# First MLP, chunk 0: its input is split on GpSimd during the last attention pair, two of its blocks stand inside that pair, and TensorE's MLP chunks are written out

## The chip, the cores and the metric

The kernel runs on one core of a Trainium2 chip. A core has TensorE (PE: matmuls), VectorE (DVE), ScalarE (ACT), GpSimd (POOL) and SyncE (SP, which here issues the DMAs). Each engine runs its own program in order, and they meet only at semaphores. The metric is the device time of one execution in microseconds (us), as the median of the runs shown.

## What is computed

A gated attention over 4 x 8 = 32 heads, then two MLPs over its 2304 token rows of width 512:

```python
scores = where(causal, -1e9, scale * q @ k.T + cum[:, None] - cum[None, :])
attn = softmax(scores); x = attn @ v           # 32 heads of 576 x 64
h = x @ w_in; g = maximum(0.01 * h, h)          # 512 -> 2048
x = g @ w_out                                   # 2048 -> 512
h = x @ w2_in                                   # 512 -> 1024
solu = h * softmax(h); ln = (solu - mean) / sqrt(var + 1e-6) * g_ln
out = ln @ w2_out                               # 1024 -> 512
```

## The kernel before

All values are 32 bit. For accuracy each operand is split into a high part, rounded for TensorE, and a low part, the rest (`xh`, `xl`; `winh`, `winl`; `gh`, `gl`), and a product takes three matmuls: high x high, high x low, low x high.

**Attention** goes over 16 pairs of heads (`pair`, hp = 0 to 15; pair 0 and pair 15 are written out, the others are a loop). A pair has ten steps, k = 0 to 9, five blocks of 128 queries for either head, the last of 64. On TensorE step k is: the scores of step k + 4 (none in the last pair from k = 6 on), `turn` (transposes of the exponentials of step k, L1028, into bank 4 or 5), and a part of `weigh` (weights x v, L1061, into banks 6 and 7). The weighing runs half a pair behind: head 2hp is weighed in steps 5 to 9, head 2hp + 1 in steps 0 to 4 of the next pair, and, after the last pair, behind it. `turn` of step k waits until VectorE has taken the transposes of step k - 2 (`lower`, L790: semaphore `pt_lo`). ScalarE does the exponentials (`exp`, L568), the copies of the transposes (`upper`, L577) and `copy_low` (L585); VectorE adds the decay (L784), makes the low parts (L790), joins a head's halves (`combine`, L800) and multiplies by the reciprocal sums (`normalise`, L825), which TensorE has turned into rows (`turn_rinv`, L1039). `normalise` writes `xT`, the MLP's input, and raises `x_done`. Pairs 0 to 3 make the first 576 tokens; chunk 0 is tokens 0 to 383.

**First MLP.** Six chunks of 384 tokens; a chunk has 16 blocks of 128 of the 2048 hidden units. `hidden(cn, p, n)` (L1115) is 12 matmuls of 384 columns into bank (n + 2) % 4; ScalarE makes `slope_h` of it (L642); VectorE makes g (L892), `gh` (L896) and `gl` (L898), together `leaky`; `project(cn, n)` is 12 matmuls (L1131, L1135) into banks 4 to 7. TensorE's order is hidden(n), project(n - 1). Chunk 0 is written out, chunks 1 to 4 are a loop with two rounds of two chunks, chunk 5 is written out.

**What feeds chunk 0.** `xh` and `xl` of chunk 0 are made in steps 6 to 9 of the last pair, by ScalarE (`chunk_hi`, L590) and VectorE (`chunk_lo`, L805). GpSimd splits v for each head (L486, L488) and the q and k of the next pair, and after the last pair's v it splits the 16 blocks of w_in (L508, L510: `win_lo` counts them), whose loads are paced by those splits through two buffers (`win_raw`). VectorE splits the blocks of w_out in chunk 0, one ahead of each `leaky` (L882, L884: `wout_lo`). Behind the last pair TensorE has: weigh of head 31 up to its first half, `turn_rinv(15)` into banks 0 and 1 (`rinv_rows`), weigh of the second half, hidden 0, hidden 1, project 0. GpSimd's order behind its loop is `split_v(15, 0)`, `split_v(15, 1)`, w_in.

## Time and profile before

| | us |
|---|---|
| median of 3 runs | 848.83 (848.69 to 849.17) |
| the profiled execution, its own time | 846.63 |
| span of its records | 844.6 |
| TensorE busy | 821.7 (97%) |
| VectorE busy | 541.0 (64%) |
| ScalarE busy | 383.0 (45%) |
| GpSimd busy | 259.3 (31%) |

In the profile's records a matmul's duration is that of its passage; successive matmuls overlap, so the pace is read from one start to the next. Attention takes the span up to about 241 us, the first MLP up to about 640 us, the second MLP the rest.

### The profile page before, as it was taken

The numbers are of one execution on the slowest core, as the hardware profiler recorded it, in microseconds if no ns is written. First come the engines' busy times: TensorE is split into PE (matmuls) and PEld (weight loads), VectorE is DVE, ScalarE is ACT, GpSimd is POOL, SyncE is SP. The second block draws the span as 40 slices with busy tenths as digits, with TensorE's granted clock in tenths as the row PEclk, the third lists the DMA queues.
The fourth block names the chain that finished last, engine by engine and source line by source line (L and its number), as shares of the span: only waits on it lengthen the run. The fifth ranks groups of instructions, "written<-read, shape, count | busy, mean of one in ns | idle before, by whom it ended". The sixth has DMA issues, their size and how long they took to land.

```text
span 844.6 us, 15353 instructions
## 1 busy us (share of the span) xinstructions
PE 821.7 (97%) x4792; PEld 751.2 (89%) x4792; DVE 541.0 (64%) x1227; ACT 383.0 (45%) x870; POOL 259.3 (31%) x272
## 2 busy tenths in 40 slices
PE   3999999999999999999999999999999999999998
PEld 3788888888889999999989999999999888888886
DVE  5788988888889644333434433434455888888872
ACT  4789999998931111111101111211114665666543
POOL 5678787787665200000000000000263311111100
PEclk9899999999989999999999999999999999999999
DMA  6666665656334310000000000000040233333441
GB/s 146 153 160 151 152 155 150 148 150 166 96 102 141 96 38 1 1 1 1 1 3 2 1 1 1 1 0 2 17 158 26 100 109 143 135 131 127 142 137 50
DMA packets 57501, 69.54 MB, mean 82 GB/s; under 512 B 23472, under 2 KB 40496, under 8 KB 57456
## 3 DMA queue, kind: packets, MB, share of 16 engines
q1 hardware_dynamic: 57456, 68.91, 29.2%
q8 instruction: 31, 0.51, 0.2%
q14 instruction: 14, 0.11, 0.0%
HBM read 55.19 MB, written 13.71 MB: 82 GB/s over the span
## 4 chain that ended last, share of the span: by engine, by line
PE 93%; DVE 2%; issue 2%; ACT 1%; POOL 1%; DMA 0%; ACTq 0%; DVEq 0%
PE bank L1115 23%; PE bank L1131 16%; PE bank L1169 10%; PE bank L1061 8%; PE bank L1135 8%; PE bank L1191 8%; PE bank L1028 6%; PE bank L1015 4%; PE bank L1011 4%; PE bank L1194 4%; PE bank L1039 1%; PE bank L1014 1%; POOL w2outl L534 0%; ACT sc L568 0%; POOL x2l L529 0%
## 5 line engine op out<-in xcount | busy, mean ns | idle before, releaser
L642 ACT ACTIVATE slope_h<-bank 128x384 f32<-128x384 f32 x96 | 47.3, 492 | 329.4 <-PE bank L1115 329.4
L892 DVE TENSOR_TENSOR g<-bank,slope_h 128x384 f32<-128x384 f32 x96 | 53.5, 557 | 205.9 <-ACT slope_h L642 205.8
L1115 PE MATMUL bank<-xl,winh 128*128 128x384 f32 x384 | 128.5, 335 | 1.1 <-issue 1.1
L1115 PE MATMUL bank<-xh,winh 128*128 128x384 f32 x384 | 128.7, 335 | 0.5 <-issue 0.5
L1131 PE MATMUL bank<-gh,wouth 128*128 128x384 f32 x384 | 128.4, 334 | 0.4 <-DVE gh L896 0.4
L1115 PE MATMUL bank<-xh,winl 128*128 128x384 f32 x384 | 128.5, 335 | 0.0
L1131 PE MATMUL bank<-gh,woutl 128*128 128x384 f32 x384 | 128.3, 334 | 0.0
L508 POOL TENSOR_SCALAR w2inh<-win_raw 128x512 fp32r<-128x512 f32 x8 | 5.5, 688 | 323.7 <-PE bank L1115 321.5
L568 ACT ACTIVATE sc<-sc,negmax 128x128 f32<-128x128 f32 (+4 forms) x160 | 96.1, 601 | 16.7 <-DVE negmax L784 15.4
L784 DVE CUSTOM_DVE_ANT_0 sc<-bank,dec 128x128 f32<-128x128 f32 (+4 forms) x160 | 85.8, 537 | 21.2 <-PE bank L1028 11.5
L790 DVE TENSOR_TENSOR ptl<-bank,pth 128x128 fp32r<-128x128 f32 (+4 forms) x160 | 76.7, 479 | 9.4 <-ACT pth L577 8.5
L1135 PE MATMUL bank<-gl,wouth 128*128 128x384 f32 x384 | 82.0, 334 | 0.0
L1011 PE MATMUL bank<-k_hh,q_hl 128*128 128x128 f32 (+2 forms) x192 | 67.4, 356 | 12.4 <-DVE q_hl L760 11.0
L1061 PE MATMUL bank<-pth,v_hl 128*128 128x288 f32 (+4 forms) x256 | 78.0, 318 | 1.1
L1028 PE MATMUL bank<-ident,sc 128*128 128x128 f32 (+1 forms) x480 | 75.0, 265 | 3.7 <-DVE ptl L790 2.6
L1015 PE MATMUL bank<-k_ll,q_hl 128*128 128x128 f32 (+2 forms) x192 | 74.3, 387 | 0.0
L1115 PEld LDWEIGHTS bank<-xl,winh 128*128 128x128 f32 x384 | 72.2, 188 | 1.4 <-issue 1.4
L1115 PEld LDWEIGHTS bank<-xh,winh 128*128 128x128 f32 x384 | 72.4, 188 | 0.8 <-issue 0.8
L1131 PEld LDWEIGHTS bank<-gh,wouth 128*128 128x128 f32 x384 | 72.1, 188 | 0.8 <-DVE gh L896 0.7
L577 ACT ACTIVATE pth<-bank 128x128 fp32r<-128x128 f32 (+4 forms) x160 | 68.9, 431 | 8.2 <-PE bank L1028 6.6
L1115 PEld LDWEIGHTS bank<-xh,winl 128*128 128x128 f32 x384 | 72.2, 188 | 0.0
L1131 PEld LDWEIGHTS bank<-gh,woutl 128*128 128x128 f32 x384 | 72.1, 188 | 0.0
(108 smaller groups left out, 1759.8 us busy)
## 6 DMA issues: line engine op xcount, KB each, us to landing
qk_raw<-in_qkT SPq DMA_DIRECT2D x64, 288.0 KB, 4.3
dec<-cum_scratch SPq DMA_DIRECT2D x31, 288.0 KB, 3.3
y_scratch<-yq SPq DMA_DIRECT2D x17, 512.0 KB, 2.7
yT<-y_scratch SPq DMA_DIRECT2D x68, 128.0 KB, 2.8
win_raw<-in_w_in SPq DMA_DIRECT2D x24, 256.0 KB, 3.0
wout_raw<-in_w_out SPq DMA_DIRECT2D x18, 256.0 KB, 2.7
out_x<-o_t SPq DMA_DIRECT2D x18, 256.0 KB, 2.9
v_raw<-in_v SPq DMA_DIRECT2D x32, 128.0 KB, 3.1
```

What stands on the lines that cost most here:

```text
L568: nc.scalar.activation(sc[i][:, 0:w], sc[i][:, 0:w], ACT.Exp, bias=negmax[:, k:k + 1], scale=-1.0, accum_out=sums[hh][:, i, 0:1]).then_inc ...
L577: nc.scalar.activation(pt_view(pth[hh], i), turned_view(k, i), ACT.Copy).then_inc(pt_hi, 1)
L784: nc.vector.tensor_tensor_reduce(by_part(sc[i], i), src, by_part(dec[hh], i), -(D ** -0.5), 3e38, ALU.add, ALU.min, negmax[:, k:k + 1]).th ...
L790: nc.vector.tensor_tensor(pt_view(ptl[hh], i), turned_view(k, i), f32(pt_view(pth[hh], i)), ALU.subtract).then_inc(pt_lo, 1)
L1011: mm(o, lhs, k_hh[hh][:, c0:c1], start=True, stop=False)
L1015: last = mm(o, lhs, k_ll[hh][:, c0:c1], start=False, stop=True)
L1028: last = nc.tensor.transpose(bank[:, 4 + k % 2, rows * j:rows * j + rows], sc[i][0:rows, P * j:P * j + P], ident[0:rows, 0:rows])
L1061: last = mm(bank[:, 6 + half, a0 - q0:HALF], v_hl[hh][:, j, :], t[hh][:, j, a0:q1], start=(j == 0 and t is pth), stop=(j == last_key and t ...
L1115: last = mm(o, w[:, n, k, :], x[:, k, :], start=(m == 0), stop=(m == len(passes) - 1))
L1131: mm(bank[:, 4 + k, 0:CH], w[:, n, P * k:P * k + P], gh[n % 2][:], start=(n == 0 and w is wouth), stop=False)
L1135: last = mm(bank[:, 4 + k, 0:CH], wouth[:, n, P * k:P * k + P], gl[n % 2][:], start=False, stop=(n == NF - 1))
L1169: last = mm(bank[:, tile_banks(t)[half], :], x[:, k, :], w[:, k, cols], start=(k == 0 and w is w2inh and x is x2h[p]), stop=(k == KD - 1 a ...
```

## The change

1. GpSimd gets `first_chunk` between the two v splits of the last pair: four copies 128 x 384 to `xh[0]` and four subtractions to `xl[0]`, after a wait for `x_done` >= 4. ScalarE's four `chunk_hi` and VectorE's four `chunk_lo` of chunk 0 go.
2. TensorE runs hidden 0 in step 9 of the last pair, ahead of that step's `turn`; hidden 1 between the first and the second half of the weighing of head 31; `turn_rinv(15)` behind all weighing, into banks 4 and 5 (`last_rows`) in place of 0 and 1.
3. Then hidden 2, hidden 3, project 0, hidden 4, project 1, and so on: three blocks ahead in place of one. At the end of chunk 0 project 13 and project 14 follow each other, and from chunk 1 on the order is as before. project 0 waits for the last `normalise`.
4. TensorE's loop over chunks 1 to 4 is written out; ScalarE's and VectorE's stay loops.

```diff
@@ -278,6 +278,8 @@
         assert score_bank(1) == row_bank + 1 and row_column + S <= 512 + score_column(1)
         rinv_rows = bank[:, row_bank:row_bank + 2, :].rearrange("p a b -> p (a b)")[:, row_column:row_column + S]
 
+        last_rows = bank[:, 4:6, :].rearrange("p a b -> p (a b)")[:, 0:S]
+
         def turned_view(k, i):
 
             n = P if i < QB - 1 else LAST
@@ -488,10 +490,22 @@
                 nc.gpsimd.tensor_tensor(v_hl[hh][:, :, D:2 * D], v_raw[hh][:], f32(v_hl[hh][:, :, 0:D]), ALU.subtract
                                         ).then_inc(v_lo, 1)
 
+            def first_chunk():
+
+                pool.wait_ge(x_done, PPB)
+                for k in range(KD):
+                    nc.gpsimd.tensor_scalar(xh[0][:, k, :], xT[:, k, 0:CH], 1.0, 1.0, ALU.mult, ALU.mult).then_inc(xs_hi, 1)
+                for k in range(KD):
+                    pool.wait_ge(xs_hi, k + 1)
+                    nc.gpsimd.tensor_tensor(xl[0][:, k, :], xT[:, k, 0:CH], f32(xh[0][:, k, :]), ALU.subtract
+                                            ).then_inc(xs_lo, 1)
+
             def pair(hp):
                 known = isinstance(hp, int)
                 for hh in range(2):
                     split_v(hp, hh, known and hp == 0)
+                    if known and hp == PAIRS - 1 and hh == 0:
+                        first_chunk()
                     if not (known and hp == PAIRS - 1):
                         split_qk(hp + 1, hh, False)
 
@@ -615,8 +629,6 @@
                         exp(hp, k + AHEAD)
                     elif not last:
                         exp(hp + 1, k + AHEAD - STEPS)
-                    if last and k >= STEPS - KD:
-                        chunk_hi(0, 0, k - STEPS + KD)
 
             act.wait_ge(consts, 5)
             act.wait_ge(dve_consts, 5)
@@ -625,7 +637,6 @@
             pair(0, True, False)
             with act.Fori(1, PAIRS - 1) as hp:
                 pair(hp, False, False)
-            act.wait_ge(x_done, PPB)
             pair(PAIRS - 1, False, True)
             spread_rinv(PAIRS - 1)
             copy_low(PAIRS - 1, 0, 1)
@@ -818,11 +829,11 @@
                     dve.wait_ge(rinv_spread, hp)
                 nc.vector.reciprocal(rinv[:, :, 0:QB], sums_e[:, :, 0:QB]).then_inc(rinv_done, 1)
 
-            def normalise(hp, pair_offset):
+            def normalise(hp, pair_offset, row):
 
                 dve.wait_ge(rinv_row, hp + 1)
                 dve.wait_ge(o_done, 4 * hp + 4)
-                nc.vector.tensor_tensor(xflat[:, bass.ds(pair_offset, S)], rinv_rows, o_pair[:], ALU.mult
+                nc.vector.tensor_tensor(xflat[:, bass.ds(pair_offset, S)], row, o_pair[:], ALU.mult
                                         ).then_inc(x_done, 1)
 
             def offset(hp):
@@ -850,12 +861,10 @@
                     if k == 7 and not first:
                         if not last:
                             dve.wait_ge(sc_ready, STEPS * hp + STEPS + 2)
-                        normalise(hp - 1, offset(hp - 1))
+                        normalise(hp - 1, offset(hp - 1), rinv_rows)
                     if k == 8:
                         combine(hp, 0, 0)
                     lower(hp, k)
-                    if last and k >= STEPS - KD:
-                        chunk_lo(0, 0, k - STEPS + KD)
 
             dve.wait_ge(consts, 5)
             for k in range(AHEAD):
@@ -874,7 +883,7 @@
             combine(PAIRS - 1, 0, 1)
             combine(PAIRS - 1, 1, 0)
             combine(PAIRS - 1, 1, 1)
-            normalise(PAIRS - 1, offset(PAIRS - 1))
+            normalise(PAIRS - 1, offset(PAIRS - 1), last_rows)
 
 
             def split_wout(n):
@@ -1029,14 +1038,14 @@
                                                sc[i][0:rows, P * j:P * j + P], ident[0:rows, 0:rows])
                 last.then_inc(turned, 1)
 
-            def turn_rinv(hp):
+            def turn_rinv(hp, row):
 
                 pe.wait_ge(rinv_spread, hp + 1)
                 for i in range(QB):
                     rows = P if i < QB - 1 else LAST
                     if rows < P:
                         pe.sem_inc(waited)
-                    turned_rinv = nc.tensor.transpose(rinv_rows[:, P * i:P * i + rows],
+                    turned_rinv = nc.tensor.transpose(row[:, P * i:P * i + rows],
                                                       rinv_wide[0:rows, i, :, :].rearrange("p h d -> p (h d)"),
                                                       ident[0:rows, 0:rows])
                 turned_rinv.then_inc(rinv_row, 1)
@@ -1063,17 +1072,37 @@
                 if j == last_key:
                     last.then_inc(pv_done, 1)
 
+            def hidden(cn, p, n, first):
+                s = NF * cn + n
+                if first:
+                    pe.wait_ge(win_lo, n + 1)
+                if n == 0:
+                    pe.wait_ge(xs_lo, KD * cn + KD)
+                if not (first and n < 4):
+                    pe.wait_ge(h_act, s - 3)
+                elif n == 0:
+                    pe.wait_ge(sc_read, STEPS * PAIRS)
+                elif n == 2:
+                    pe.wait_ge(x_done, PAIRS - 1)
+                o = bank[:, hidden_bank(n), 0:CH]
+                passes = [(w, x, k) for k in range(KD) for w, x in ((winh, xh[p]), (winl, xh[p]), (winh, xl[p]))]
+                for m, (w, x, k) in enumerate(passes):
+                    last = mm(o, w[:, n, k, :], x[:, k, :], start=(m == 0), stop=(m == len(passes) - 1))
+                last.then_inc(h_ready, 1)
+
             def pair(hp, first, last):
                 for k in range(STEPS):
                     if k == 6 and not first:
                         pe.wait_ge(sc_read, STEPS * hp + STEPS - 1)
-                        turn_rinv(hp - 1)
+                        turn_rinv(hp - 1, rinv_rows)
                     if k == STEPS - 1 and not first and not last:
                         pe.wait_ge(x_done, hp)
                     if k < STEPS - AHEAD:
                         scores(hp, k + AHEAD)
                     elif not last:
                         scores(hp + 1, k + AHEAD - STEPS)
+                    if last and k == STEPS - 1:
+                        hidden(0, 0, 0, True)
                     turn(hp, k, first)
                     for half, j in WEIGHED[k % QB]:
                         if k >= QB:
@@ -1089,31 +1118,15 @@
             with pe.Fori(1, PAIRS - 1) as hp:
                 pair(hp, False, False)
             pair(PAIRS - 1, False, True)
-            pe.wait_ge(x_done, PAIRS - 1)
             for parts in WEIGHED[:2]:
                 for half, j in parts:
                     weigh(PAIRS - 1, 1, half, j)
-            turn_rinv(PAIRS - 1)
+            hidden(0, 0, 1, True)
             for parts in WEIGHED[2:]:
                 for half, j in parts:
                     weigh(PAIRS - 1, 1, half, j)
-
-
-            def hidden(cn, p, n, first):
-                s = NF * cn + n
-                if first:
-                    pe.wait_ge(win_lo, n + 1)
-                if n == 0:
-                    pe.wait_ge(xs_lo, KD * cn + KD)
-                if not (first and n < 4):
-                    pe.wait_ge(h_act, s - 3)
-                elif n == 2:
-                    pe.wait_ge(x_done, PAIRS)
-                o = bank[:, hidden_bank(n), 0:CH]
-                passes = [(w, x, k) for k in range(KD) for w, x in ((winh, xh[p]), (winl, xh[p]), (winh, xl[p]))]
-                for m, (w, x, k) in enumerate(passes):
-                    last = mm(o, w[:, n, k, :], x[:, k, :], start=(m == 0), stop=(m == len(passes) - 1))
-                last.then_inc(h_ready, 1)
+            turn_rinv(PAIRS - 1, last_rows)
+
 
             def project(cn, n, first):
 
@@ -1122,7 +1135,7 @@
                 if first:
                     pe.wait_ge(wout_lo, n + 1)
                     if n == 0:
-                        pe.wait_ge(o_done, 2 * HEADS)
+                        pe.wait_ge(x_done, PAIRS)
                 elif n == 0:
                     pe.wait_ge(x2_act, 2 * cn)
                     pe.wait_ge(x2_dve, 2 * cn)
@@ -1144,12 +1157,15 @@
                     elif not first:
                         project(cn - 1, NF - 1, False)
 
-            chunk(0, 0, True)
+            hidden(0, 0, 2, True)
+            for n in range(NF):
+                if n + 3 < NF:
+                    hidden(0, 0, n + 3, True)
+                if n < NF - 1:
+                    project(0, n, True)
             pe.wait_ge(wout_lo, NF)
-            with pe.Fori(0, (CHUNKS - 2) // 2) as m:
-                chunk(2 * m + 1, 1, False)
-                chunk(2 * m + 2, 0, False)
-            chunk(CHUNKS - 1, 1, False)
+            for cn in range(1, CHUNKS):
+                chunk(cn, cn % 2, False)
 
 
             def hidden2(t, p):
```

The two places where TensorE's program differs most, and GpSimd's. First TensorE in steps 8 and 9 of the last pair and behind it; `sc3` and `sc4` are the exponentials of steps 8 and 9, `pth1` and `v_hl1` belong to head 31. Before:

```order
L1028 MATMUL bank<-ident_49,sc3_88 128x128 x4
L1061 MATMUL bank<-pth0_90,v_hl0_81 128x288
L1061 MATMUL bank<-ptl0_92,v_hl0_81 128x288
L1028 MATMUL bank<-ident_49,sc4_89 128x64 x5
...
L1061 MATMUL bank<-ptl1_93,v_hl1_82 128x32
L1039 MATMUL bank<-ident_49,rinv_wide_101 128x128 x4
L1039 MATMUL bank<-ident_49,rinv_wide_101 128x64
L1061 MATMUL bank<-pth1_91,v_hl1_82 128x288
...
L1061 MATMUL bank<-ptl1_93,v_hl1_82 128x64
L1115 MATMUL bank<-xh0_55,winh_53 128x384
```

The same stretch of TensorE's program now, from the transposes of step 8 to hidden 2:

```order
L1037 MATMUL bank<-ident_49,sc3_88 128x128 x4
L1070 MATMUL bank<-pth0_90,v_hl0_81 128x288
L1070 MATMUL bank<-ptl0_92,v_hl0_81 128x288
L1090 MATMUL bank<-xh0_55,winh_53 128x384
...
L1037 MATMUL bank<-ident_49,sc4_89 128x64 x5
...
L1070 MATMUL bank<-ptl1_93,v_hl1_82 128x32
L1090 MATMUL bank<-xh0_55,winh_53 128x384
...
L1070 MATMUL bank<-ptl1_93,v_hl1_82 128x64
L1048 MATMUL bank<-ident_49,rinv_wide_101 128x128 x4
L1048 MATMUL bank<-ident_49,rinv_wide_101 128x64
L1090 MATMUL bank<-xh0_55,winh_53 128x384
```

hidden 0 now stands ahead of the transposes of step 9, hidden 1 in the middle of head 31's weighing, and the turning of the reciprocal sums behind it.

GpSimd behind its loop over the pairs; `v_hl0` and `v_hl1` are the two heads of the last pair. Before:

```order
L486 TENSOR_SCALAR v_hl0_81<-v_raw0_79 128x5x64
L488 TENSOR_TENSOR v_hl0_81<-v_raw0_79,v_hl0_81 128x5x64
L486 TENSOR_SCALAR v_hl1_82<-v_raw1_80 128x5x64
L488 TENSOR_TENSOR v_hl1_82<-v_raw1_80,v_hl1_82 128x5x64
L508 TENSOR_SCALAR winh_53<-win_raw0_59 128x512
L510 TENSOR_TENSOR winl_54<-win_raw0_59,winh_53 128x512
```

GpSimd at the same place now:

```order
L488 TENSOR_SCALAR v_hl0_81<-v_raw0_79 128x5x64
L490 TENSOR_TENSOR v_hl0_81<-v_raw0_79,v_hl0_81 128x5x64
L497 TENSOR_SCALAR xh0_55<-xT_52 128x384 x4
L500 TENSOR_TENSOR xl0_56<-xT_52,xh0_55 128x384 x4
L488 TENSOR_SCALAR v_hl1_82<-v_raw1_80 128x5x64
L490 TENSOR_TENSOR v_hl1_82<-v_raw1_80,v_hl1_82 128x5x64
L522 TENSOR_SCALAR winh_53<-win_raw0_59 128x512
L524 TENSOR_TENSOR winl_54<-win_raw0_59,winh_53 128x512
```

The eight new instructions stand ahead of the v split of head 31 and of every w_in split.

## Rows read from the trace of the kernel before

**Rows 1.** Windows by stage: length, each engine's busy time (instructions), TensorE clock, DMA share.

```profile
230.00:235.00 5.00, 3.49 (x28) 2.80 (x27) 4.19 (x11) 4.54 (x13) 4.33 (x5) 1.00 0.18 54
235.00:240.00 5.00, 4.73 (x22) 4.15 (x21) 3.82 (x9) 2.29 (x5) 4.57 (x4) 0.53 0.37 107
240.00:245.00 5.00, 5.00 (x27) 5.00 (x26) 3.10 (x4) 0.90 (x2) 3.86 (x4) 0.78 0.20 56
280.00:640.00 360.00, 358.42 (x2067) 357.78 (x2065) 150.40 (x296) 54.48 (x115) 22.25 (x22) 1.00 0.06 17
```

**Rows 2.** Timeline of TensorE, last pair to chunk 0: start, us, instruction [idle before, releaser].

```profile
232.57 0.63 PE L1028 MATMUL bank<-ident,sc 128*128 128x128 f32 x4 [0.37 <-DVE ptl L790]
233.17 0.29 PE L1061 MATMUL bank<-ptl,v_hl 128*128 128x288 f32 x1
234.60 0.49 PE L1028 MATMUL bank<-ident,sc 64*128 64x64 f32 x5 [1.14 <-issue]
...
237.41 1.41 PE L1039 MATMUL bank<-ident,rinv_wide 128*128 128x128 f32 x5 [0.27 <-ACT rinv_wide L597]
238.75 0.61 PE L1061 MATMUL bank<-pth,v_hl 128*128 128x288 f32 x1
...
241.06 0.67 PE L1115 MATMUL bank<-xh,winh 128*128 128x384 f32 x1
...
246.38 0.44 PE L1131 MATMUL bank<-gh,wouth 128*128 128x384 f32 x1 [0.40 <-DVE gh L896]
...
248.56 0.33 PE L1115 MATMUL bank<-xh,winh 128*128 128x384 f32 x1
...
252.72 0.33 PE L1115 MATMUL bank<-xh,winh 128*128 128x384 f32 x1
```

**Rows 3.** Timeline of TensorE, the reciprocal sums of the pair before, at full clock.

```profile
229.95 0.81 PE L1039 MATMUL bank<-ident,rinv_wide 128*128 128x128 f32 x5
230.69 0.44 PE L1028 MATMUL bank<-ident,sc 128*128 128x128 f32 x2
```

**Rows 4.** Timeline of GpSimd, v of head 31, then w_in blocks 0, 2, 6.

```profile
229.00 0.46 POOL L486 TENSOR_SCALAR v_hl<-v_raw 128x320 fp32r<-128x320 f32 x1 [4.79 <-issue]
...
231.09 1.29 POOL L510 TENSOR_TENSOR winl<-win_raw,winh 128x512 fp32r<-128x512 f32 x1
...
235.80 1.79 POOL L510 TENSOR_TENSOR winl<-win_raw,winh 128x512 fp32r<-128x512 f32 x1
...
249.99 1.33 POOL L510 TENSOR_TENSOR winl<-win_raw,winh 128x512 fp32r<-128x512 f32 x1
```

**Rows 5.** Groups of GpSimd's instructions, 28 to 222 us: count, busy us, mean ns, idle before.

```profile
L473 POOL TENSOR_TENSOR k_ll<-qk_raw,k_hh 128x576 fp32r<-128x576 f32 x29 | 41.3, 1425 | 2.4
...
L488 POOL TENSOR_TENSOR v_hl<-v_raw,v_hl 128x320 fp32r<-128x320 f32 x28 | 24.5, 875 | 2.3
...
L471 POOL TENSOR_SCALAR k_hh<-qk_raw 128x576 fp32r<-128x576 f32 x28 | 18.8, 671 | 0.0
L486 POOL TENSOR_SCALAR v_hl<-v_raw 128x320 fp32r<-128x320 f32 x28 | 12.8, 458 | 30.9 <-PE bank L1061 30.9
```

**Rows 6.** Timeline of VectorE, from the last normalise to the second w_out split.

```profile
242.28 0.76 DVE L825 TENSOR_TENSOR xT<-bank,o_pair 128x576 f32<-128x576 f32 x1
...
243.80 1.66 DVE L884 TENSOR_TENSOR woutl<-wout_raw,wouth 128x512 fp32r<-128x512 f32 x1
...
245.96 0.36 DVE L896 CAST gh<-g 128x384 fp32r<-128x384 f32 x1
...
247.28 0.69 DVE L884 TENSOR_TENSOR woutl<-wout_raw,wouth 128x512 fp32r<-128x512 f32 x1
```

**Rows 7.** Timeline of TensorE where its MLP loop goes back, chunk 2 to 3.

```profile
437.85 0.33 PE L1131 MATMUL bank<-gh,wouth 128*128 128x384 f32 x1
...
440.57 0.44 PE L1115 MATMUL bank<-xh,winh 128*128 128x384 f32 x1 [0.48 <-issue]
...
444.13 0.33 PE L1131 MATMUL bank<-gh,wouth 128*128 128x384 f32 x1
```

## The prediction

> **What bounds the kernel.** I read the table by stage first. From 280 to 640 us TensorE is busy for 358.42 of 360 us at full clock [rows 1]: nothing on another engine can shorten the MLP, only the missing 1.6 us can come back. Then the stages around the change of phase: 3.49 us busy of 5 from 230 us, and after it two stretches at mean clock 0.53 and 0.78 [rows 1], that is, the granted clock was the lower level (1.2 GHz) for part of both, where it was 2.4 GHz before and after. So the timeline of TensorE there comes next [rows 2], and a count of what each stretch would take with no wait and at full clock. The cause is to be looked for in what releases the rows with idle time: transposes of step 8 (on VectorE's low part of step 6), of step 9 (the previous matmul starts at 233.17, this one at 234.60), the reciprocal sums, project 0 [rows 2].
>
> **Losses at the change of phase, before.** The clock: `turn_rinv` takes 1.34 us from start to start at the low level (237.41 to 238.75) and 0.74 at the full one (229.95 to 230.69) [rows 2, 3], a factor of 1.8. From about 235.2, where the records' durations lengthen, to 241.06, TensorE works 5.6 us besides the 0.27 wait; at a factor of 1.8 that is 5.6 - 5.6 / 1.8 = 2.5 us too many. Hidden 0 loses another 0.6 before the clock is back. The waits: step 9 starts at 234.60, and it was due about 0.1 after the start at 233.17, so 1.33 us; step 8 shows 0.37 of idle and started some 0.5 late; the sums 0.27; project 0 about 0.55, from its due start (241.06 + 24 matmuls of 0.1733 + the 0.6 = 245.8) to 246.38 [rows 2]. The pace 0.1733 is 4.16 us, 248.56 to 252.72, over 24 matmuls [rows 2]. Together 5.75 us.
>
> **Part 1, the split on GpSimd.** GpSimd was idle for 4.79 us up to 229.00, thus from 224.2, behind v of head 30 [rows 4]. Its price has no row of its own width. 128x320 and 128x576 are 458 and 671 ns for the copy, 875 and 1425 for the subtraction [rows 5]; between them 384 columns give 0.51 and 1.01, and starts follow each other about 0.03 sooner than that: 4 x 0.48 + 4 x 0.98 = 5.85 us. Bounds: 5.3 at the 320-column prices, 8.4 at those of 576. I take 5.85, since 384 is near 320. It ends at 230.05, so v of head 31 starts 1.05 later than at 229.00, and with it the whole w_in row. The first w_in block was ready at 231.09 + 1.29 = 232.38 [rows 4] and is now ready at about 233.45. Queued behind: v of head 31, ready at 231.4 and first used behind step 9, which began at 234.60 [rows 2] and begins later now; the loads of w_in blocks 2 to 5, on SyncE, each issued when a split frees a buffer. The third block was there at 235.80 + 1.79 = 237.6 [rows 4], so at 238.7 now, and hidden 2 needs it at 241.3 by the sum below. ScalarE and VectorE lose eight instructions of about 0.5 us each in steps 6 to 9. Worth nothing by itself: step 9's wait is covered otherwise (part 2).
>
> **Part 2, hidden 0 and 1 inside.** Step 8's wait stays: what it waits for comes ahead of the removed instructions. At 233.27 hidden 0 is next and waits for w_in block 0 and a semaphore's way, so to 233.5: 0.2 in place of 1.33. It takes 2.08 us, to 235.6; step 9's transposes need the low part of step 7, long done by then. The wait of 0.27 for the sums is gone, because `turn_rinv` comes 4 us later in the program. TensorE is then without work for 0.6 us in two pieces, where it was for 1.5 us (0.37 and 1.14) before the clock fell [rows 2], and solid matmuls follow, so I take the clock to stay up; nothing in the trace proves it. The last weighing then ends (next start) at 241.06 - 1.33 + 0.2 - 0.27 - 2.5 - 0.74 (`turn_rinv` behind it) + 4.16 (hidden 0 and 1) = 240.6.
>
> **Part 3, what sets project 0.** Two paths start there. TensorE: `turn_rinv` 0.74, hidden 2 and 3, 4.16: ready at 245.5. VectorE: the last weighing, `copy_low`, `combine`, then `normalise` at 242.28 where the weighing made way for hidden 0 at 241.06 [rows 2, 6], so 1.2 later; `turn_rinv` runs beside it and does not last longer. From normalise's start to the end of `gh` of block 0 it is 245.96 + 0.36 - 242.28 = 4.04 [rows 6], of which `woutl` is 1.66. That gives 240.6 + 1.2 + 4.04 = 245.8, and project 0 at 245.9: a stall of 0.4, the new last wait. Before, project 0 stood at 246.38 with hidden 2 and 3 still to do; the same point is 246.38 + 4.16 = 250.54. **Gain 4.6 us.** In the rest of chunk 0 VectorE owes `gh` of block n at 4.16n behind project 0, as before, and before no such wait stands after 248.56, while VectorE now never waits for a hidden block, so it runs no later. The blocks of w_in are needed about one and a half blocks sooner against the splits: block 6, the first whose load is queued on SyncE behind a w_out load, was split at 249.99 + 1.33 = 251.3 [rows 4], and hidden 6 stands at 245.9 + 3 x 4.16 - 2.08 = 256.3. In hand: 5 us, and more later, since one w_in block comes per w_out split, at VectorE's pace. At the end project 13 and 14 run back to back; `gh` of 14 waits for project 12 and takes 0.36 [rows 6], under the 2.08 of project 13. Cost: nothing.
>
> **Part 4, written out.** At the one place where the loop goes back, project 15 starts at 437.85 and the next one at 444.13: 6.28 us against 4.16 [rows 7]. **Gain 2.1 us**; entry and exit of the loop show no wait. ScalarE and VectorE keep their loops; they were busy for 54.48 and 150.40 of 360 us [rows 1], about 0.6 and 1.7 of a block's 4.16, and their own way back has to fit into the rest. Bounds 0 and 2.1; I take 2.1, because the code written out before (chunk 0 with the first half of the body, some 190 us) shows no wait of this kind. The Trainium skill (Runtime: NRT & Kernel Launch, Instruction fetch mechanics) says that a taken branch whose target is outside the fetched window stalls for the fetch, and that straight code is fetched ahead; by it the gain is whole for TensorE, as in the sum.
>
> **Sum.** 4.6 + 2.1 = 6.7 us. The profiled execution's own time is 846.63 (span 844.6), 2.2 under the median. Span to 837.9, own time to 839.9, and, with the same 2.2 between them, the median to 848.83 - 6.7 = **842.1**.
>
> **Rivals.**
> - *VectorE is faster or slower behind normalise.* `woutl` took 1.66 us beside a GpSimd subtraction and 0.69 without [rows 6]. Its partner in time is now w_in block 5, due at about 243.7. Without a collision project 0 is bound by TensorE at 245.5: 0.4 better, 841.7. With `woutl` and `gh` both delayed by a GpSimd instruction it is 1 us worse, 843.1. The Trainium skill (SBUF — State Buffer, two separate sides) calls this port pair an exclusive lock that the first to start keeps for the whole instruction; by it `woutl`, starting at 243.2 to 243.4, would go ahead of that subtraction, which is the case of 841.7, unless the copy ahead of it holds it up. Both are inside my first case's range.
> - *The clock falls all the same.* 0.4 of idle at step 8 and 0.2 at hidden 0 remain. Then the 3.1 us (2.5 + 0.6) are not gained: 845.2. Against it: the fall came after the wait of 1.14.
> - *The loop's loss comes back* as ScalarE's or VectorE's own way back, or as waits for the longer code: 842.1 + 2.1 = 844.2. Against it: the rows of part 4.
> - *The change doesn't cover the wait: GpSimd late, the slower side.* hidden 0 stands ahead of step 9, so every microsecond that w_in block 0 is late beyond 233.3 is TensorE's. At the 576-column prices the split takes 2.5 us more; hidden 0 starts at 236.0, and after such a wait the clock falls as before: 842.1 + 2.5 + 3.1 = 847.7. It decides against the change from 6.7 - 3.1 = 3.6 us late, that is, from a split of 9.5 us on; at 11.7 us, twice my price, the time is 842.1 + 5.85 + 3.1 = 851.0. Against it: beside a busy VectorE in earlier pairs GpSimd keeps its means over 28 instructions [rows 5].
>
> **How the numbers follow.** Forecast 842.1 with its bounds 841.3 to 843.3: 0.70. The clock falls (844.5 to 845.5): 0.11. The loop's loss stays (844.2): 0.09. GpSimd late: 0.06, half of it within 0.2% of before or slower. Something else: 0.04. The range 841.2 to 845.3 takes in the first three. A measurement of this kernel can tell about 0.2%, 1.7 us, from no change: faster means under 847.1. Faster 0.93, same 0.04, slower 0.03.
>
> **What would show it.** GpSimd's eight instructions between 224.2 and 230.1, copies near 0.51, subtractions near 1.01; w_in block 0 at 233.4; hidden 0 at 233.5 with idle of about 0.2 before it; the table by stage with clock 1.00 from 230 to 250; `turn_rinv` in 0.74 at 240.6; project 0 at 245.9 released by `gh` after some 0.4; no row with an idle "issue" near 437; TensorE busy in 280 to 630 without a gap. Wrong would be: a clock under 0.9 in any of those stages, hidden 0 after 234.5, a project in chunk 0 that waits for `gh` or w_in again, or a wait of the MLP near 437 that has ScalarE or VectorE as releaser.

## The result, and the profile after

| us | before | after |
|---|---|---|
| median (lowest to highest, runs) | 848.76 (847.49 to 849.17, 4) | 840.13 (838.0 to 840.71, 4) |
| profiled execution, own time | 846.63 | 840.66 |
| its span | 844.6 | 838.7 |

The ratio is 0.9896, with a 95% interval of 0.9875 to 0.9917: 8.6 us less, where 6.7 were forecast. The direction was right; 840.13 lies 1.1 below the low end of the range. The profiled execution is 6.0 us shorter than the one of before, less than the medians are apart, and this contradiction is what the experiments had to clear up as well.

The table by stage of after, in the windows of [rows 1] (the work in the first three is not quite the same, since after is 1.14 us later at that point, see below):

```profile
230.00:235.00 5.00, 4.62 (x35) 3.96 (x35) 4.16 (x12) 4.47 (x12) 4.83 (x7) 1.00 0.01 2
235.00:240.00 5.00, 5.00 (x35) 4.68 (x35) 2.25 (x6) 1.77 (x4) 3.91 (x6) 1.00 0.37 107
240.00:245.00 5.00, 5.00 (x33) 4.76 (x32) 2.35 (x4) 0.90 (x2) 4.03 (x5) 1.00 0.38 108
280.00:640.00 360.00, 360.00 (x2074) 359.26 (x2072) 153.43 (x297) 57.04 (x120) 27.17 (x25) 1.00 0.06 18
```

The clock stands at 1.00 in all four, where [rows 1] had 0.53 and 0.78, and TensorE has no gap in 360 us, where it had 1.58 us. TensorE's whole list of waits is now short (in total, times, longest):

```profile
PE bank L1020 <- DVE q_hl L771: 11.0, 1, 11.0
PE bank L1037 <- DVE ptl L801: 2.5, 2, 2.1
PE bank L1020 <- DVE negmax L795: 1.4, 1, 1.4
PE bank L1185 <- POOL x2l L543: 0.2, 1, 0.2
```

The first and third are at the start of the kernel, and so is 2.1 us of the second; the rest of the second is step 8's. No row says "issue" any more. GpSimd around the new split, to be set beside [rows 4]:

```profile
225.33 1.95 POOL L497 TENSOR_SCALAR xh<-xT 128x384 fp32r<-128x384 f32 x4
227.24 3.92 POOL L500 TENSOR_TENSOR xl<-xT,xh 128x384 fp32r<-128x384 f32 x4
231.14 0.45 POOL L488 TENSOR_SCALAR v_hl<-v_raw 128x320 fp32r<-128x320 f32 x1
...
233.21 1.28 POOL L524 TENSOR_TENSOR winl<-win_raw,winh 128x512 fp32r<-128x512 f32 x1
```

The eight instructions take 231.14 - 225.33 = 5.81 us (5.85 forecast), and w_in block 0 is there at 234.49. TensorE at the change of phase, to be set beside [rows 2]:

```profile
231.09 0.81 PE L1048 MATMUL bank<-ident,rinv_wide 128*128 128x128 f32 x5
...
233.73 0.63 PE L1037 MATMUL bank<-ident,sc 128*128 128x128 f32 x4 [0.38 <-DVE ptl L801]
...
234.54 0.44 PE L1090 MATMUL bank<-xh,winh 128*128 128x384 f32 x1
...
236.85 0.52 PE L1037 MATMUL bank<-ident,sc 64*128 64x64 f32 x5
...
238.47 0.42 PE L1090 MATMUL bank<-xh,winh 128*128 128x384 f32 x1
...
241.83 0.86 PE L1048 MATMUL bank<-ident,rinv_wide 128*128 128x128 f32 x5
242.62 0.44 PE L1090 MATMUL bank<-xh,winh 128*128 128x384 f32 x1
```

Step 8's wait of 0.38 is as before. Hidden 0 follows without an idle time, then step 9, hidden 1, the weighing, the sums (0.79 from start to start, full clock) and hidden 2, all without one. Project 0 starts at 246.92, again with no wait; VectorE shows why, beside [rows 6]:

```profile
243.03 0.76 DVE L836 TENSOR_TENSOR xT<-bank,o_pair 128x576 f32<-128x576 f32 x1
...
244.28 0.98 DVE L893 TENSOR_TENSOR woutl<-wout_raw,wouth 128x512 fp32r<-128x512 f32 x1
245.19 0.55 DVE L901 TENSOR_TENSOR g<-bank,slope_h 128x384 f32<-128x384 f32 x1
245.76 0.87 DVE L905 CAST gh<-g 128x384 fp32r<-128x384 f32 x1
```

`gh` of block 0 is done at 246.63. `woutl` took 0.98, not 1.66, and `gh` 0.87, not 0.36.

**A measure that repeats.** The reciprocal sums of pair 14 (`turn_rinv` inside the last pair, 229.95 in [rows 3]) are the last landmark ahead of the change. Time up to them is called the start here, and time from them to the end of the span the rest. Every profile below divides so; the own time is 1.8 to 2.0 us more than the span in each. Spans are read to 0.1 us, so a rest is good to about 0.05.

| us | start | rest | rest less before's |
|---|---|---|---|
| before | 229.95 | 614.65 | |
| before again (`same`) | 231.47 | 614.63 | 0.0 |
| after | 231.09 | 607.61 | -7.0 |
| after again (`again`) | 231.86 | 607.64 | -7.0 |

Of an unchanged kernel the rest repeats within that reading; the change is worth **7.0 us** of it. Its two parts: before, from the landmark to project 0 with hidden 2 and 3 still owed, 246.38 + 4.16 - 229.95 = 20.59; after, 246.92 - 231.09 = 15.83; so 4.8 us at the change of phase (4.6 forecast). The other 2.2 us are the loop's way back, 6.28 - 4.16 = 2.1 (2.1 forecast), and 0.1 in before's first project block (246.38 to 250.65). The start lies ahead of what the change shortens, and differs by 1.5 us even between the two profiles of before.

### The profile page after: what moved, and what is told of

Its sections match the earlier page's. It is cut to its first block, busy times and chain, and to the rows that moved or that the text cites. A ratio compares the mean times of both kernels' runs of the same rounds, so it can differ in the third digit from the quotient of the medians.

```text
span 838.7 us, 15267 instructions
## 1 busy us (share of the span) xinstructions
PE 819.2 (98%) x4792; PEld 749.5 (89%) x4792; DVE 540.1 (64%) x1223; ACT 381.6 (45%) x866; POOL 265.6 (32%) x280
## 4 chain that ended last, share of the span: by engine, by line
PE 94%; issue 1%; ACT 1%; DVE 1%; POOL 1%; DMA 0%; DVEq 0%; ACTq 0%
PE bank L1090 24%; PE bank L1144 16%; PE bank L1185 10%; PE bank L1070 8%; PE bank L1148 8%; PE bank L1207 8%; PE bank L1037 6%; PE bank L1024 4%; PE bank L1020 4%; PE bank L1210 4%; PE bank L1023 1%; PE bank L1048 1%; POOL w2outl L548 0%; ACT sc L582 0%; POOL x2l L543 0%
## 5 line engine op out<-in xcount | busy, mean ns | idle before, releaser
L582 ACT ACTIVATE sc<-sc,negmax 128x128 f32<-128x128 f32 (+4 forms) x160 | 96.1, 601 | 16.4 <-DVE negmax L795 15.4
```

Of the source, the lines that this page charges most:

```text
L582: nc.scalar.activation(sc[i][:, 0:w], sc[i][:, 0:w], ACT.Exp, bias=negmax[:, k:k + 1], scale=-1.0, accum_out=sums[hh][:, i, 0:1]).then_inc ...
```

## The experiments

**1. Both kernels once more, unchanged** (`same` is before, `again` is after).

> The kernel before, unchanged, looked at again. Theory A (the forecast's 6.7 us is right from place to place, and the missing 2 us lie between the profiled execution of before, 846.63, and its usual ones, 848.8): other executions of this kernel show their matmuls at the low clock for longer than the first profile did, at the start (11 to 31 us, where the first profile had a full-speed spell from 20.1 to 24) and perhaps behind the last pair; a profile at 848.8 would have the change of phase about 1 us or more later than the first one. Theory B (the median is above the profile by something outside the span): the span is 844.6 again, whatever the time.

> The changed kernel, unchanged, looked at again, for the spread of its executions. Counted from the end of the last common point (TensorE's turn_rinv of pair 14 in the last pair) to the end of the span, before took 614.65 us in two profiles and the changed kernel 607.61 in one, 7.0 less. Theory A (the change brings 7.0 us and the rest of the 8.6 is the chance of when the start of an execution is fast): 607.6 again from that point, a ratio to before of 0.9917, a median about 841.1. Rival (the change also helps in runs that no profile has caught): a ratio of 0.990 or under again.

Measured: `same` 847.71 (842.43 to 849.24, 12 runs) beside 848.11 of before (843.14 to 849.36, 27 runs), ratio 0.9996 [0.9978, 1.0014]; `again` 839.53 (835.22 to 841.29, 6) beside 847.12 (841.76 to 849.43, 19), 0.9911 [0.9886, 0.9936]. Each kernel scatters over 6 to 8 us, while the two profiles of each agree in the rest. So most of the spread must be in the start, and four runs are too few to average it.

**2. The loop alone.** `unroll` is before with TensorE's loop written out; `keeploop` is after with the loop kept.

```diff
-            with pe.Fori(0, (CHUNKS - 2) // 2) as m:
-                chunk(2 * m + 1, 1, False)
-                chunk(2 * m + 2, 0, False)
-            chunk(CHUNKS - 1, 1, False)
+            for cn in range(1, CHUNKS):
+                chunk(cn, cn % 2, False)
```

> The kernel before with only TensorE's loop over MLP chunks 1 to 4 written out. Theory A: the 2.1 us at the way back of the loop go, and nothing else: 846.6 to 846.8, no wait in TensorE's row from 260 to 640 us. Rival (the way back costs nothing, or the longer code costs as much as it saves): 848.8.

> The changed kernel with TensorE's loop over chunks 1 to 4 kept as in before. Theory A: 2.1 us slower than the changed kernel, so about 842.2, with the wait at the way back as before. Rival (the written-out code brought more than the loop's wait, for instance a better start): more than 3 us slower, 843.2 or over.

Measured: `unroll` 844.65 (843.28 to 846.11, 10), 0.9962 [0.9949, 0.9975], rest 612.64, 2.0 less than before. `keeploop` 842.39 (840.46 to 843.97, 6), 0.9931 [0.9911, 0.995], rest 610.45, 2.8 more than after. `keeploop`'s TensorE where the loop goes back, beside [rows 7]:

```profile
437.56 0.43 PE L1090 MATMUL bank<-xh,winh 128*128 128x384 f32 x1 [0.99 <-issue]
440.62 0.33 PE L1090 MATMUL bank<-xl,winh 128*128 128x384 f32 x1 [1.39 <-issue]
```

From project to project the block at the way back takes 6.98 us, 2.8 over 4.16, where before had 2.1 over it: the same loop has two prices in two programs. Written out it costs nothing in either, and ScalarE's and VectorE's loops, which stayed, cost TensorE nothing. `unroll`'s median is 3.5 us under before's, 1.5 more than its rest accounts for: an edit far behind the start comes with such a difference too.

**3. Cover the wait without the change.** `filler` is before with eight matmuls of 288 columns, whose result nobody reads, ahead of step 9's transposes.

```diff
+                    if last and k == STEPS - 1:
+                        pe.wait_ge(sc_read, STEPS * PAIRS)
+                        for _ in range(FILL):
+                            mm(bank[:, 2, 0:HALF], q_hl[1][:, 0:P], k_hh[1][:, 0:HALF], start=True, stop=True)
```

> The kernel before with eight matmuls of 288 columns (1.06 us) whose result nobody reads, ahead of step 9's transposes in the last pair, where TensorE stood idle 1.14 us. All waits stay where they are. If the clock's fall at the change of phase is the work of that idle piece: no fall, 3.1 us less, 845.7 against 848.8. If the fall is due to the narrow or sparse work as such, or the waits are what cost the time: 848.8, with matmuls of double duration behind the last pair as before.

Measured: 849.92 (848.83 to 852.28, 12), 1.0024 [1.0013, 1.0036]: slower. TensorE in two places, the change of phase and the loop's way back:

```profile
238.68 0.86 PE L1040 MATMUL bank<-ident,rinv_wide 128*128 128x128 f32 x5 [1.01 <-ACT rinv_wide L598]
239.78 0.38 PE L1062 MATMUL bank<-pth,v_hl 128*128 128x288 f32 x1 [0.24 <-DVE o_pair L801]
241.84 0.67 PE L1120 MATMUL bank<-xh,winh 128*128 128x384 f32 x1
...
444.65 0.55 PE L1120 MATMUL bank<-xh,winh 128*128 128x384 f32 x1 [3.80 <-issue]
...
448.41 0.34 PE L1136 MATMUL bank<-gh,wouth 128*128 128x384 f32 x1
```

The clock stayed full past the place where it had fallen, but TensorE then waited 1.01 for the sums, and 0.24 more, and the clock fell after that (0.67 for hidden 0's first matmul, where after's has 0.44). The 1.01 is not the filler's doing: `same`, the unchanged kernel, has it too.

```profile
238.94 1.41 PE L1039 MATMUL bank<-ident,rinv_wide 128*128 128x128 f32 x5 [1.01 <-ACT rinv_wide L597]
```

The sums stand 7.45 to 7.47 us behind the landmark in all five profiles of kernels that keep the split on ScalarE and VectorE (237.41 - 229.95 in before, 238.94 - 231.47 in `same`, 238.68 - 231.22 here, and `unroll` and `before_port`). Where the clock fell early, at about 235 in before, TensorE reached them with 0.27 us to wait; where it stayed at 1.00 until about 238, as in `same`, with 1.01. So up to the sums neither the low clock nor the wait at step 9 set the time; the sums did. What the filler gained is a full clock for `turn_rinv` (0.86 for 1.41). From the landmark to project 0 the gain is 0.5 us; the rest is 617.68, 3.0 more than before's. The loss came from elsewhere: the loop's way back cost 3.80 us of idle, and hidden behind it ran at the lower clock (448.41 - 444.65 = 3.76 for 12 matmuls that take 2.08), together about 5.6 us where before had 2.1. The edit stands some 200 us ahead of that place, and the loop's own code is the same; that only its position changed is inferred. Of what was expected neither held: the clock fell though step 9's wait was filled, and the time is not that of before.

**4. The split on GpSimd alone.** `pool_only` is before with the first part of the change, and TensorE's program as before.

```diff
                     split_v(hp, hh, known and hp == 0)
+                    if known and hp == PAIRS - 1 and hh == 0:
+                        first_chunk()
...
-                    if last and k >= STEPS - KD:
-                        chunk_hi(0, 0, k - STEPS + KD)
...
-                    if last and k >= STEPS - KD:
-                        chunk_lo(0, 0, k - STEPS + KD)
```

> The kernel before with only chunk 0's input split moved to GpSimd; TensorE's program is that of before. By the forecast this is worth nothing by itself: ScalarE and VectorE lose eight instructions in steps 6 to 9, but step 9 waits for step 7's low part, ahead of which stand only one of them on VectorE (0.96 us) and one on ScalarE. From turn_rinv of pair 14 to project 0: 16.4 us as before, or 15.4 if the wait of 1.14 at step 9 was the work of those two. Rival: the later w_in blocks make it slower, 17 us.

Measured: 844.41 (843.07 to 845.24, 7), 0.997 [0.9943, 0.9997]; rest 611.45, 3.2 less than before.

```profile
233.60 0.49 PE L1035 MATMUL bank<-ident,sc 64*128 64x64 f32 x5 [0.19 <-issue]
235.46 0.86 PE L1046 MATMUL bank<-ident,rinv_wide 128*128 128x128 f32 x5
237.70 0.42 PE L1122 MATMUL bank<-xh,winh 128*128 128x384 f32 x1
```

VectorE, first in before (the split's first subtraction and step 7's low part, for which step 9 waits), then here:

```profile
232.41 0.96 DVE L805 TENSOR_TENSOR xl<-xT,xh 128x384 fp32r<-128x384 f32 x1
...
233.96 0.54 DVE L790 TENSOR_TENSOR ptl<-bank,pth 128x384 fp32r<-128x384 f32 x1
```

```profile
232.95 0.55 DVE L799 TENSOR_TENSOR ptl<-bank,pth 128x384 fp32r<-128x384 f32 x1
```

Here step 9 waits 0.19 us instead of 1.14, the sums wait for nothing, and the clock never falls (1.00 in the window from 230 to 245). Step 7's low part is done at 234.50 in before and 233.50 here, and step 9 starts 0.10 later in both: its wait came from one instruction of the split, the subtraction of 0.96 us that stood on VectorE ahead of that part. Three of the four subtractions stood ahead of the reciprocals (`RECIPROCAL` at 236.39 in before, 234.44 here), and with them gone the sums stand 235.46 - 229.85 = 5.61 us behind the landmark instead of 7.46. VectorE had no idle time from 232.0 to 237.9 in before; this queue is what held TensorE. Project 0 comes 241.96 - 229.85 = 12.1 behind the landmark, 4.3 sooner than before's 16.4. About 0.9 of it is lost again in chunk 0: project 1 starts at 246.75 and project 2 at 251.21, so these two blocks take 4.79 and 4.46 in place of 4.16. With one block ahead VectorE's work is needed at once; project 1 has 0.27 of idle for `gh`. The way back takes 0.3 more (2.4). `keeploop`, whose way back takes 2.8, has 610.45, so TensorE's new order adds (611.45 - 2.4) - (610.45 - 2.8) = 1.4 us, and part 1 brings the other 3.4 of the 4.8. (Counted in this order; the new order without part 1 was not run.) The expectation, 16.4 or 15.4 us to project 0, missed: it counted step 9's wait and left out the sums and the clock.

**5. How far ahead.** `two_ahead` is after with project n ahead of hidden n + 3.

```diff
             for n in range(NF):
-                if n + 3 < NF:
-                    hidden(0, 0, n + 3, True)
                 if n < NF - 1:
                     project(0, n, True)
+                if n + 3 < NF:
+                    hidden(0, 0, n + 3, True)
```

> The changed kernel with project n ahead of hidden n + 3 in chunk 0, so TensorE is two blocks ahead in place of three. By the forecast project 0 waits for the low and high parts of block 0, which are there 3.4 to 4 us behind the last normalise whatever TensorE does: TensorE has hidden 2 only, and stands idle for about 2 us. 2.0 us slower than the changed kernel, perhaps more if the clock falls. Rival (the third block ahead hides nothing): the same time.

Measured: 841.32 (837.39 to 842.15, 7), 0.9938 [0.9917, 0.9958]; rest 609.73, 2.1 more than after, at one row:

```profile
241.45 0.44 PE L1144 MATMUL bank<-gh,wouth 128*128 128x384 f32 x1 [1.82 <-DVE gh L905]
```

The clock stays at 1.00 through this wait. Normalise, w_out's split and `gh` need a hidden block's time more than hidden 2 alone gives; the third block covers them, with about 0.3 to spare (246.63 to 246.92 in after). No wait follows in chunk 0 in either kernel.

**6. GpSimd late.** `late` is after with ten more copies, each waiting for the last, ahead of the split.

```diff
+                for i in range(10):
+                    nc.gpsimd.tensor_scalar(xh[0][:, 0, :], xT[:, 0, 0:CH], 1.0, 1.0, ALU.mult, ALU.mult).then_inc(spent, 1)
+                    pool.wait_ge(spent, i + 1)
```

> The changed kernel with ten more copies of 128x384 ahead of GpSimd's first_chunk, each waiting for the one before, some 5.7 us more for GpSimd. Tests the forecast's slower rival, that lateness of GpSimd goes to TensorE one for one, with the fall of the clock on top. By it: hidden 0 starts 5.6 us late, a fall of the clock behind it as in the kernel before (3 us), together 8.5 to 9 us slower than the changed kernel, that is slower than before by 1.5. Rival (the wait alone): 5.6 us slower, still faster than before.

Measured: 848.43 (843.26 to 849.98, 10), 1.0015 [0.9993, 1.0038]; rest 615.81, 8.2 more than after and 1.2 more than before.

```profile
238.28 0.69 PE L1094 MATMUL bank<-xh,winh 128*128 128x384 f32 x1 [5.76 <-POOL winl L528]
242.41 0.79 PE L1041 MATMUL bank<-ident,sc 64*128 64x64 f32 x5
```

The wait goes one for one into the time (5.8), and the fallen clock adds the other 2.4: hidden 0 takes 4.13 us to the next start instead of 2.31. This is the prediction's slower rival, made to happen: with GpSimd 5.8 us late the change costs 1.2 us of rest instead of bringing 7.0.

**7. The start.** In the first 25 us VectorE's scan of the gates (`gate_cum`) took 2.44 or 2.45 us in nine of the fourteen profiles and 1.35 to 1.70 in the other five, and the start was 229.0 to 231.9 in the nine and 224.8 to 225.9 in the five. `again`, VectorE and then GpSimd:

```profile
12.41 0.95 DVE L875 TENSOR_SCALAR gate_ln<-gate_ln 32x576 f32<-32x576 f32 x1
13.39 2.44 DVE L877 TENSOR_TENSOR_SCAN gate_cum<-gate_one,gate_ln 32x576 f32<-32x576 f32 x1
...
22.27 0.29 DVE L795 CUSTOM_DVE_ANT_0 sc<-bank,dec 128x128 f32<-128x128 f32 x1 [3.33 <-issue]
```

```profile
12.38 0.67 POOL L473 TENSOR_SCALAR k_hh<-qk_raw 128x576 fp32r<-128x576 f32 x1
13.13 1.50 POOL L475 TENSOR_TENSOR k_ll<-qk_raw,k_hh 128x576 fp32r<-128x576 f32 x1
```

and `two_ahead`, the same instructions:

```profile
12.33 0.44 DVE L875 TENSOR_SCALAR gate_ln<-gate_ln 32x576 f32<-32x576 f32 x1
12.80 1.70 DVE L877 TENSOR_TENSOR_SCAN gate_cum<-gate_one,gate_ln 32x576 f32<-32x576 f32 x1
...
19.42 0.29 DVE L795 CUSTOM_DVE_ANT_0 sc<-bank,dec 128x128 f32<-128x128 f32 x1 [1.81 <-DMA dec<-cum_scratch]
```

```profile
12.34 0.96 POOL L473 TENSOR_SCALAR k_hh<-qk_raw 128x576 fp32r<-128x576 f32 x1
13.39 2.33 POOL L475 TENSOR_TENSOR k_ll<-qk_raw,k_hh 128x576 fp32r<-128x576 f32 x1
```

Where GpSimd's copy started 0.03 us ahead of VectorE's `gate_ln`, VectorE's instructions are the long ones (0.95 and 2.44); where it started 0.01 behind, GpSimd's are (0.96 and 2.33). The other profiles without the wait below agree: in all nine with a scan of 2.44 or 2.45 the copy started first, by 0.03 to 0.30 us, and in `two_ahead` and `warm` `gate_ln` did, by 0.01 and 0.20. Head 1's first decay step, which hangs on the scan through a DMA, comes 2.85 us sooner in the second. The Trainium skill (SBUF — State Buffer, two separate sides) has this as an exclusive lock that goes to whoever starts first, and these rows agree.

Four kernels test it: `before_port` and `port` are before and after with GpSimd's subtraction held until the scan is done, `warm` is after with 28 matmuls at the very start, to bring the clock up, and `port_warm` has both.

```diff
                 if first:
+                    pool.wait_ge(gate_step, 4)
...
+            pe.wait_ge(dve_consts, 3)
+            for _ in range(WARM):
+                mm(bank[:, 7, :], gate_one[:, 0:P].bitcast(F32R), gate_one[:, 0:512].bitcast(F32R), start=True, stop=True)
```

> The changed kernel with 28 matmuls of 512 columns on a tile of ones, from the first microseconds on, while TensorE has nothing to do until 11.0 us. Their result is read by nobody. Theory A (the start, 11 to 31 us, is slow because TensorE's clock is at its low level there, and what varies between executions is for how long): matmuls of the first scores at full speed (0.28 us where they took 0.44), the point of turn_rinv of pair 14 comes 1.5 to 4 us sooner, and the spread of the times shrinks. Rival (the start is bound by the loads and by VectorE): less than 0.5 us.

> The kernel before with one wait more: GpSimd's first subtraction for head 1 (about 13 us) waits until VectorE's scan of the gates is done. Theory S (the times spread over 842 to 849 because at 12.4 us VectorE's gate_ln and scan and GpSimd's split of head 1 want the shared SBUF port in either order: scan 2.44 us behind GpSimd, 1.70 ahead of it, and the decay rows of head 1 come 2.9 us later through the DRAM in the first case): the scan takes 1.70 in every execution, turn_rinv of pair 14 comes at 226 to 228, and the times lie near 843 to 845 with a spread of about 2. Rival (the spread is the clock's alone): 847 to 849 as before.

> The changed kernel with the same wait. Theory S: the start is alike in both, so this kernel and the kernel before with the wait differ by the 7.0 us of the change alone: times near 836 to 838, and from turn_rinv of pair 14 to the end 607.6. If the 8.6 us between the medians are the change's own: 8.6 less than the kernel before with the wait.

> The changed kernel with the wait and with the 28 matmuls on ones at the start. If clock and port each cost time at the start: the fastest of all, 833.5 to 835, turn_rinv of pair 14 at 224 to 225 in every execution. If the port's order was all: as with the wait alone.

| | median us (lowest to highest, runs) | ratio to before | start | rest |
|---|---|---|---|---|
| `warm` | 836.84 (834.22 to 839.98, 6) | 0.9896 [0.987, 0.9922] | 224.82 | 607.58 |
| `before_port` | 842.93 (842.81 to 844.39, 5) | 0.9947 [0.9927, 0.9966] | 225.94 | 614.96 |
| `port` | 835.44 (835.0 to 837.41, 4) | 0.986 [0.9837, 0.9884] | 225.61 | 607.59 |
| `port_warm` | 834.88 (834.5 to 837.88, 4) | 0.9858 [0.9833, 0.9884] | 225.11 | 607.59 |

`before_port` on GpSimd, and then on VectorE:

```profile
14.49 1.42 POOL L475 TENSOR_TENSOR k_ll<-qk_raw,k_hh 128x576 fp32r<-128x576 f32 x1 [1.84 <-DVE gate_cum L870]
```

```profile
12.99 1.35 DVE L870 TENSOR_TENSOR_SCAN gate_cum<-gate_one,gate_ln 32x576 f32<-32x576 f32 x1
...
19.38 0.29 DVE L786 CUSTOM_DVE_ANT_0 sc<-bank,dec 128x128 f32<-128x128 f32 x1 [1.94 <-PE bank L1017]
```

One wait takes most of the scatter out of the start. It brings 5.2 us to before and 4.1 to 4.7 to after, against after's two measurements at other times. The spread is 1.6 us over five runs of `before_port`, 2.4 over four of `port` and 3.4 over four of `port_warm`, where before has 6.9 over eleven; so few runs show less spread in any case, and the medians are the surer sign. `warm` alone stayed as scattered as `again` (834.22 to 839.98), presumably since the race stayed. Its first scores did run at the full pace (0.29 us for 288 columns, 0.44 in after). Beside the wait it is worth 0.5 us, which the few runs don't tell from nothing.

The scan is only a part of what the race costs. After, and then `port`:

```profile
33.01 0.39 PE L1020 MATMUL bank<-k_hh,q_hl 128*128 128x512 f32 x1
```

```profile
27.51 0.39 PE L1022 MATMUL bank<-k_hh,q_hl 128*128 128x512 f32 x1
```

These are the second of two such scores. The first come at 23.70 in after and 21.36 in `port`, 2.3 us apart, and the second 5.5 apart; from there to the landmark both take 198.1 us (198.0 to 198.6 in all fourteen profiles). The 3.2 us between are TensorE at the low pace: the nine profiles with the long scan are at the full pace for good (0.29 or 0.30 for 288 columns) from 29.4 to 33.4 us on, the other five from 22.4 to 23.4 on. In after TensorE waits 2.14 us for VectorE at 22.97, in `port` it doesn't wait there. So the start is decided in the first 34 us. `port` and `port_warm` beat both kernels. With the wait in both, the change is worth 842.93 - 835.44 = 7.5 us in the medians and 7.4 in the rest: this is the size of the change. (0.3 of it is the way back, which takes 6.60 us in `before_port` and 6.28 in before.)

## Why the prediction was right, and where it was not

- **The losses before, and what ends them.** Right in size: 4.8 us at the change of phase for 4.6. The shares are no property of the kernel: `same` has 1.01 of wait at the sums and a full clock there, where the profile that the forecast read has 0.27 and a low one, and project 0 comes 16.4 us behind the landmark in both. What held TensorE up to the sums was VectorE's queue (`pool_only`), which the forecast did not name.
- **Part 1, the price on GpSimd.** Right: 5.81 us for 5.85; w_in block 0 at 234.49, for 233.45 + 1.14 of later start = 234.59.
- **Part 1, "Worth nothing by itself".** Wrong: `pool_only` gains 3.2 us of rest. The argument looked at the new place of the work only. The old place had a cost: one subtraction, 0.96 us and not "about 0.5", stood ahead of step 9's input, and three ahead of the sums. Without them the waits of 1.14 and of 0.27 to 1.01 are gone, and the clock stays up. The sum came out all the same, because hidden 0 ahead of step 9 covers the same wait: two ways to one gain, and the prediction gave all of it to the second.
- **Part 2, the clock and its 0.2 us.** The clock stayed up at the change of phase, in after, `again`, `keeploop`, `port` and `pool_only` alike. "The fall came after the wait of 1.14" fits before alone: in `same` the clock stood at 1.00 for at least 1.3 us behind that wait, and in `filler` it fell without it. What makes it fall is left open, for `two_ahead` waited 1.82 and kept it. Of the 0.2 at hidden 0 there was about half: due at 233.27 + 1.14 = 234.41, started at 234.54.
- **Part 3, the stall of 0.4 at project 0.** It is not there. TensorE sets project 0, as the first rival's better case had it, though the terms were others: `woutl` 0.98 and `gh` 0.87, together 1.85, where 2.02 was taken, and the last weighing ended at 241.83, for 240.6 + 1.14 = 241.7. The third block ahead is worth 2.1 us (`two_ahead`), and nothing waits later in chunk 0.
- **Part 4, the loop.** Right: `unroll` 2.0, and 2.2 in after. The lower bound of 0 did not come. What was missed is that this cost is no constant (last section).
- **The sum for the profiled execution** was own time 839.9, and the record has 840.66; of the difference, the rest is 0.3 better than forecast, and the start 1.1 worse.
- **The step that failed: "with the same 2.2 between them".** The forecast carried the difference between before's profiled execution and its median over to after. It was no property of the kernel. By own time less 2.0 and less the rest, before's median had a start of 848.76 - 2.0 - 614.65 = 232.1 and its profile one of 229.95; after's median had 840.13 - 2.0 - 607.61 = 230.5 and its profile 231.09. So the first measurement holds 7.0 us of change and 1.6 of start. The range gave the start no room at all, and 840.13 fell out of it below. Why before's four runs all had slow starts and after's did not is left open. The scatter of one kernel (835.22 to 841.29 in `again`) is large enough for it, but that the change moves the odds of the start a little isn't excluded: over ten runs of after and 73 of before the medians are 839.6 and 847.75, 8.2 us apart. What sets a start is shown (experiment 7): which of two engines starts first at 12 us, and how long TensorE stays at the low pace behind it, 224.8 to 231.9 us in the profiles. The forecast had no term for it.
- **The rival "GpSimd late"** never came true by itself, but its mechanism did in `late`: the wait one for one, plus 2.4 us for the clock, where 3.1 was put. "It decides from 3.6 us late" fits less well: at 5.8 late the loss is 1.2 of rest, so the point is at about 4.6, if the clock costs the same there.

## What to carry to other kernels

Moving work off an engine has two effects, the cover it gets at the new place and the queue it leaves at the old one; cost both, each with the other left out. Read a change from a landmark ahead of it to the end, since that part of an unchanged kernel repeats within the 0.05 us of the reading here while whole executions scatter over 6; and where a kernel scatters, look first for two engines that start on the same port within a few tenths of a microsecond, because one semaphore wait that fixes their order was worth 4 to 5 us. A wait that TensorE shows need not be what sets its time: filling 1.14 us of it gained 0.5, since the next thing that it needs came at the same moment either way. What helped was to shorten the queue that both waited for. Compare two profiles of the unchanged kernel before the shares of waits and clock are taken for its own.

## What the runs showed of the hardware that was not expected

**The way back of TensorE's loop has no fixed price.** From project to project the block there takes 6.28 us in before and 6.37 in `same`, 6.57 in `pool_only`, 6.60 in `before_port`, 6.98 in `keeploop` and 9.80 in `filler`, where the idle time of 3.80 brought the clock down too: 2.1 to 5.6 us over 4.16 for the same body. Only what stands ahead of the loop differs, and in `pool_only` and `before_port` even that only on other engines, though their 0.2 to 0.3 over before is not much beside the 0.1 between before's two profiles. That its place decides is inferred from this; no run shifted the code and did nothing else. Written out, the same work showed no idle time of the kind.

**The granted clock of a window can miss a spell at the lower level.** In after the window from 20 to 30 us has the clock at 1.00,

```profile
20.00:30.00 10.00, 7.86 (x35) 6.32 (x34) 5.35 (x19) 5.42 (x17) 6.28 (x7) 1.00 0.80 190
```

but its scores take 0.77 us for 512 columns, and 0.47 in before's profile (the second fence):

```profile
23.70 0.77 PE L1020 MATMUL bank<-k_hh,q_hl 128*128 128x512 f32 x1
24.28 0.33 PE L1023 MATMUL bank<-maskb,identb 128*128 128x128 bf16 x1
```

```profile
23.21 0.47 PE L1011 MATMUL bank<-k_hh,q_hl 128*128 128x512 f32 x1
23.53 0.23 PE L1014 MATMUL bank<-maskb,identb 128*128 128x128 bf16 x1
```

From start to start that is 0.58 us (24.28 - 23.70), and 0.32 before (23.21 to 23.53): the factor of 1.8 that the prediction read between the two levels. By its pace TensorE was at the level of 1.2 GHz there, whatever the record of the clock says. The clock's record alone would have hidden the 3.2 us of experiment 7. Before's profile reached the full pace at 30.6 us and `same`'s at 33.4, and that is why before's start is 1.5 us ahead, with the scan as slow in both: their second scores of 512 columns stand at 31.96 and 33.52.

**One engine's short instruction holds another's.** Which of two instructions starts 0.01 or 0.03 us earlier decides whether VectorE's scan takes 2.44 us and GpSimd's subtraction 1.50, or 1.70 and 2.33, and the execution's time follows by 4 us and more, most of it at TensorE's low pace afterwards.
